# Two parts of each late attention pair share one gap, and earlier units move a gap later

**Profile.** One profiled execution on the slowest core, in us unless ns is written; L12 is line 12 of the kernel. 1 busy time (PEld: TensorE's weight loads), 2 busy tenths in 40 slices (PEclk: granted clock), 3 DMA queues, 4 the chain that ended last, 5 costly groups with the idle time before them and its releaser, 6 DMA issues.

```text
span 421.8 us, 10448 instructions
## 1 busy us (share of the span) xinstructions
PE 394.1 (93%) x4324; PEld 373.8 (89%) x4324; DVE 263.4 (62%) x523; ACT 169.8 (40%) x349; POOL 151.3 (36%) x165
## 2 busy tenths in 40 slices
PE   2666879999999999999999999999999999999997
PEld 1665778889899989999999999999899999899996
DVE  5987689999545674446553533215796862796762
ACT  4788455666141754113341121112663221564210
POOL 2999432989503561002000207771035010025000
PEclk9999999999999999999999999999999999999999
DMA  8990337564334000000042575530000002000002
GB/s 282 419 406 31 104 125 265 216 178 149 107 141 143 2 2 2 2 2 2 2 169 61 181 320 126 140 108 2 0 2 1 2 19 95 0 0 2 0 20 93
DMA packets 13080, 41.36 MB, mean 98 GB/s; under 512 B 1512, under 2 KB 5610, under 8 KB 12266
## 3 DMA queue, kind: packets, MB, share of 16 engines
q1 hardware_dynamic: 9648, 24.16, 17.3%
q0 software_dynamic: 1008, 13.01, 7.9%
q10 hardware_dynamic: 2378, 3.54, 2.4%
HBM read 37.16 MB, written 4.72 MB: 99 GB/s over the span
## 4 chain that ended last, share of the span: by engine, by line
PE 83%; POOL 5%; DVE 5%; issue 3%; ACT 2%; DMA 1%; SPq 0%; POOLq 0%; DVEq 0%; ACTq 0%
PE PS L1338 23%; PE PS L1340 22%; PE PS L1339 22%; PE PS L1366 4%; POOL R L508 3%; PE PS L1422 3%; DMA R<-r_dram 1%; POOL WP L493 1%; DVE TF L1017 1%; DVE ST L1008 1%; PE PS L1400 1%; PE PS L1433 1%; DVE AT L990 1%; PE PS L1545 1%; PE PS L1538 1%
## 5 line engine op out<-in xcount | busy, mean ns | idle before, releaser
L1160 DVE SCALAR_TENSOR_TENSOR HL<-PS,HH 128x384 fp32r<-128x384 f32 x48 | 26.8, 558 | 77.7 <-ACT HH L823 77.7
L823 ACT ACTIVATE HH<-PS 128x384 fp32r<-128x384 f32 x48 | 23.6, 492 | 90.7 <-PE PS L1340 90.7
L1338 PE MATMUL PS<-W2H,HH 128*128 128x384 f32 x144 | 49.7, 345 | 0.0
L1340 PE MATMUL PS<-W2H,HL 128*128 128x384 f32 x144 | 48.2, 335 | 0.0
L1339 PE MATMUL PS<-W2L,HH 128*128 128x384 f32 x144 | 48.2, 334 | 0.0
L1338 PE MATMUL PS<-UTH,W1H 128*128 128x384 f32 x138 | 47.7, 346 | 0.0
L1340 PE MATMUL PS<-UTH,W1L 128*128 128x384 f32 x138 | 46.2, 335 | 0.0
L1339 PE MATMUL PS<-UTL,W1H 128*128 128x384 f32 x138 | 46.1, 334 | 0.0
L508 POOL TENSOR_TENSOR R<-R,WP 128x384 f32<-128x384 f32 x40 | 40.2, 1007 | 9.5 <-ACT UK L685 5.0
L973 DVE TENSOR_TENSOR KW<-KW,WP 128x384 f32<-128x384 f32 x40 | 33.1, 828 | 8.9 <-PE PS L1366 8.4
L1340 PE MATMUL PS<-SGH,ZL 128*128 128x384 f32 x96 | 32.1, 334 | 0.0
(11 more groups left out here) (164 smaller groups left out, 982.3 us busy)
## 6 DMA issues: line engine op xcount, KB each, us to landing
KW<-kw_dram SPq DMA_DIRECT2D x6, 768.0 KB, 6.0
RAW<-w_dram SPq DMA_DIRECT2D x12, 384.0 KB, 4.5
R<-r_dram SPq DMA_DIRECT2D x8, 384.0 KB, 5.3
V<-v_dram SPq DMA_DIRECT2D x8, 288.0 KB, 6.5
W1H<-w_dram POOLq DMA_DIRECT2D x1, 2304.0 KB, 9.6
W2H<-w_dram POOLq DMA_DIRECT2D x1, 2304.0 KB, 9.3
SGH<-w_sgt_dram POOLq DMA_DIRECT2D x1, 2304.0 KB, 12.7
RAW<-w_sgt_dram SPq DMA_DIRECT2D x6, 384.0 KB, 3.3
```

What stands on the lines that cost most here:

```text
L823: act.activation(HH[:, f % HSLOT, :], hidden_bank(n, f), ACT.Relu).then_inc(s_hh, 1)
L1160: dve.scalar_tensor_tensor(HL[:, f % HSLOT, :], hidden_bank(n, f), 0.0, HH[:, f % HSLOT, :].bitcast(F32), ALU.max, ALU.subtract).then_inc( ...
L1338: pe.matmul(dst, lh, rh, start=start, stop=False)
L1340: return pe.matmul(dst, ll, rh, start=False, stop=stop)
```

**Timings so far.**

| what | before |
|---|---|
| median of three runs | 428.63 us (425.17 to 428.72) |
| profiled execution, its own time | 423.83 us |
| its span | 421.8 us |
| TensorE matmuls (PE) busy | 394.1 us, 93% |
| VectorE (DVE) busy | 263.4 us, 62% |
| ScalarE (ACT) busy | 169.8 us, 40% |
| GpSimd (POOL) busy | 151.3 us, 36% |
| PE busy from 84 to 206 us (the MLP of batch 0 with the woven units) | 120.50 of 122.00 us |
| PE's share of the chain that ended last | 83% |
| granted clock in all 40 slices | 9 tenths or more |

**Computes.**

```python
for t in range(S):
    kt, vt, rt, wt = (k[:, :, t], v[:, :, t], r[:, :, t], w[:, :, t])
    cur = np.einsum('bhd,bhe->bhde', u[None] * kt, vt)
    y[:, :, t] = np.einsum('bhd,bhde->bhe', rt, state + cur)
    state = wt[:, :, :, None] * state + np.einsum('bhd,bhe->bhde', kt, vt)
...
X = np.fft.fft(np.fft.fft(x, axis=1), axis=2)
u = x + np.real(X)
un = (u - mu) / np.sqrt(var + 1e-06)
x = u + np.maximum(un @ w_ch1, 0.0) @ w_ch2
...
h = gelu(x @ w_in); u, v = halves of h
out = x + (u * (w_sg @ norm(v) * g_ln + b_sg)) @ w_out
```

**Change tried.** Three edits of the plan. The inner and the outer part of each pair 4 to 7 stand in one gap. Level 2 of pairs 4 and 5 is put one gap later, as are the levels, `kt`, `kv` and `chain` behind it (by one or two gaps). An empty gap follows level 5 of pairs 4 and 5, and another stands in front of each shared gap. So pair 5's outer part, `prepare` and `first` of pairs 6 and 7, the levels of pairs 6 and 7 and pair 6's `kt`, `kv`, `chain` and inner part stand one gap later; pair 6's outer part and pair 7's `kt`, `kv`, `chain` and inner part stand where they stood, and pair 7's outer part and last `fold` a gap earlier.

```diff
         def tail(q, more):
-            late = [] if q == 4 else [[("prepare", 6)]] if q == 5 else [[]]
-            return [[("kt", q)] + more, [("kv", q), ("chain", q, 1, 5)], [("chain", q, 6, 10)]] + late + [[("within", q)], [("across", q)]]
+            late = [[("prepare", 6)], []] if q == 5 else [[]]
+            return [[("kt", q)] + more, [("kv", q), ("chain", q, 1, 5)], [("chain", q, 6, 10)]] + late + [[("within", q), ("across", q)]]
 
-        units = [[("level", 4, 2)], [], [("level", 4, 3)], [], [("level", 4, 4)], [], [("level", 4, 5)]] + tail(4, []) + tail(5, [])
+        units = [[], [("level", 4, 2)], [], [("level", 4, 3)], [], [("level", 4, 4)], [], [("level", 4, 5)], []] + tail(4, []) + tail(5, [])
         units += [[], [("first", 6)], [], [("prepare", 7)], [("first", 7)]]
         for lev in range(1, NLEV):
             units += [[], [("level", 6, lev)]] if lev in (1, 3) else [[("level", 6, lev)]]
         units += [[]] + tail(6, []) + tail(7, [("fold", 4, 7, 0), ("fold", 4, 7, 1)])
         units += [[("fold", 7, 8, 0), ("fold", 7, 8, 1)]]
```

**Effect.** Change in run time: -0.52%.

| | before | changed |
|---|---|---|
| median of 20 runs | 427.10 us (424.79 to 430.31) | 423.95 us (422.01 to 427.43) |
| ratio, 95% interval | | 0.9948 (0.9926 to 0.9970) |
| profiled execution, its own time | 423.83 us | 427.37 us |
| its span | 421.8 us | 425.3 us |
| PE busy | 394.1 us | 397.6 us |

What follows compares the result with a forecast made beforehand. TensorE was taken as the limit where the change acts; gains of 1.3 us against a 1.2 us wait left nothing measurable beside the median of 428.63 us. Predicted 428.0 us, between 424.5 and 430.0.

Steps and rivals of the forecast that it cites:

- A loss of 1.2 us: At pair 7's scores, TensorE waits about 1.2 us for ScalarE's preparation, which now stands behind two casts and ends near 143.5.
- Within 1%: Whole kernel: time changes by no more than 1% either way; chance 0.88.
- That TensorE bounds the kernel here: From 84 to 206 us TensorE is busy 120.50 of 122.00 us; only its waits and switches can change the time.
- Level 2's wait: Level 2 of pairs 4 and 5: both halves' waits for VectorE's level 1 picks, 0.35 and 0.40 us, go; gain 0.75 us.
- Sharing a gap: Outer part directly behind inner part, pairs 4 to 7: saves a switch, 0.1 us a pair, 0.4 us in all.
- The key transposition of pair 4: Pair 4's key transposition gets more room; estimated gain 0.2 us.
- The way to 433 us: Pair 7's late preparation makes TensorE wait 1.5 us more at each of three levels: 433 us; slower by over 1%, chance 0.07.

Runs made afterwards that it cites:

- the execution of 436.14 us: Kernel before with only the inner and outer parts sharing one gap, at the inner part's place; first measurement, one execution: 436.14 us (measured again: ratio 0.9995).

**Why the prediction was right and where it failed.**

The forecast was 428.0 us, no measurable change: gains of 1.3 us against a wait of 1.2 us. Measured was a gain of 0.52% (0.30 to 0.74%), about 2.2 us. A loss of 1.2 us in that sum did not come. Against the 428.63 us of the first three runs of the kernel before that is 426.4 us (428.63 x 0.9948), inside the range of 424.5 to 430.0 us; over 20 runs each the kernel before has 427.10 us and the changed one 423.95. Within 1%, the likeliest case of the forecast, is what came; that the sum would be zero was wrong. That the time fell into the range owes more to its width, taken from the spread of the runs, than to the sum.

**The main cause.** Level 2 of pairs 4 and 5 stood directly behind the first hidden product and waited for VectorE's picks of level 1. With a hidden product of 1.5 us in between it costs TensorE 1.75 us instead of 2.79. Putting this unit alone back into the first gap lengthened the stretch of TensorE around the change from 114.38 to 116.14 us, against 116.51 us before the change, and turned the gain of 0.5% into none (ratio 1.0021, interval 0.9995 to 1.0048). Among executions of like clock it took 424.8 us, the kernel before 425.0 and the changed one 422.8. So 1.76 of the 2.13 us hang on it in that trace: 1.04 us at level 2, and 0.73 us at pair 4's key transposition, whose keys VectorE then finished later. The second amount is less firm than the first: with level 2 in this same place that transposition cost 0.90 or 0.91 us in three other traces and 3.08 us in a fourth. The move is not enough alone: with the levels and pair 4 a gap later and no other room, 0.94 us came back, since the inner part of pair 4 then waited for a chain of states that VectorE had to interrupt for the next hidden block.

**That TensorE bounds the kernel here** was right: the stretch got shorter by 2.13 us and what follows it by nothing (222.4 us in both), and the measured gain is 2.2 us.

**Level 2's wait**, put at 0.75 us, is right in kind and short in size: 1.04 us. The two recorded idle times were counted; that two halves also take longer than one run was not. Two rows of 0.92 us against one of 1.62 us are 0.22 of the missing 0.29 us.

**Sharing a gap**, put at 0.1 us a pair, is worth 0.06 to 0.08 us by the price of the two parts: with the sharing alone, at the inner part's place, the stretch took 116.37 us instead of 116.51 and the time did not change (ratio 0.9995). The saved switch is mostly spent on a wait of the outer part for the inner one.

**The key transposition of pair 4**, put at 0.2 us, gained 0.25 us.

**Not forecast** were 0.42 us at the inner parts of pairs 4 and 5, which had waited 0.15 and 0.27 us for the end of their chains; with the shared gap at the outer part's place and nothing else moved both waits were gone. Nor were 0.20 us at level 2 of pairs 6 and 7. That unit cost 1.94 to 1.96 us in the three kernels in which pairs 6 and 7 stand one or two gaps later, and 2.14 or 2.15 us in all others, so the gain goes with the later places; by which engine was not tried.

**The step that failed** is the loss. ScalarE's preparation of pair 7 was forecast to come behind two casts and to end 1.2 us after TensorE wanted the scores that read it: "TensorE, with one output product of nine matmuls (1.5 us) behind the transposes, wants the scores near 142.3. It waits about 1.2 us." The plan was read wrongly. The list `late` of pair 4 was taken to be empty as before; after the change it holds one empty gap. So everything behind pair 4's chain stands a gap later than was counted and than the section on the change says: from pair 5's keys to pair 6's inner part two gaps later than before (pair 5's inner part three), pair 6's outer part and pair 7's keys to its inner part one gap later, and only its outer part and the last `fold` where they stood. Two products now lie between the transposes and the scores of pair 7, not one. ScalarE's preparation ends at 147.13 us and the scores begin at 147.70. The mechanism itself is real: without that one empty gap TensorE waited 1.00 us there, the scores cost 2.13 us instead of 1.05, and the stretch took 115.71 us instead of 114.38. The forecast described that kernel, and not the changed one.

**The way to 433 us**, in which the late preparation of pair 7 makes TensorE wait again at three levels, did not show even in the kernel without that empty gap: behind the 1.00 us at the scores level 2 of pairs 6 and 7 cost 1.94 us and each of their other levels 1.75, as in the changed kernel.

**What to carry to other kernels.**

Where small units are woven between the products of a saturated engine, what a place is worth is read at the unit: its price in starts of the saturated engine, beside the price of a unit that waits for nothing. Count the places by writing out the list, gap by gap, for each engine; one gap decided here whether TensorE waited 1.00 us for the scores of a pair or not at all. Moving one unit later moves also where the other engines' parts of it fall among their own fixed work, and the wait can come back there.

**What the runs showed of the hardware.**

The granted clock fell to half (0.50 from 44 to 52 us, the 1.2 GHz level) in the profiled execution of the changed kernel and stayed at 1.00 in that of the kernel before, with the same work up to there. Ahead of it TensorE had waited 1.71 and 0.42 us for VectorE in the one, 1.01 and 0.42 us in the other. The time follows it: of the 20 executions of the changed kernel the 10 with a mean granted clock of 0.995 or more have a median of 422.8 us and the others 425.1; for the kernel before it is 425.0 us (18) and 427.1 (5). The Trainium skill ("TensorE: Matmul & The Clock Gate", Part 1) says that full speed is granted or withdrawn by how busy the array has been and that the moment varies between runs; the traces agree in so far as in the execution of 436.14 us a wait of 2.23 us in the middle of dense work was followed by 4 us at a mean of 0.62. In that execution the wait so cost a second time. The length of the waits does not settle it at 44 us: with the shared gap at the outer part's place TensorE had waited 1.02 and 0.41 us for VectorE, as in the kernel before, and the clock fell all the same, from 46.6 to 50.0 us. Why executions differ there stays open.

VectorE's update of the keys, 128 x 384 with both inputs in SBUF, took from 0.55 to 2.30 us in the changed kernel. One that took 1.90 us (106.58 to 108.48, with level 2 put back) lay beside a GpSimd subtraction of 1.85 us from 106.21 to 108.06: its end comes 0.42 us behind the end of that, where an undisturbed update takes 0.55. In the eight traces 29 updates with a decay began while such a subtraction ran, and every one ended 0.41 to 0.42 us behind it; in the changed kernel one that began 0.03 us ahead of a subtraction took 0.55 us, and the subtraction 2.23. The Trainium skill ("SBUF — State Buffer", "SBUF: two separate sides") says that the pair of ports which the two engines share is locked by one instruction for its whole length when VectorE reads two SBUF inputs; the traces agree. It offers how putting level 2 back could make the key transposition of pair 4 late, by changing which updates meet a subtraction; no run isolated that.
